# The loop over heads written out in a fused attention and two-MLP kernel

**Trace summary.** How to read it: one execution, slowest core, us unless ns; L and a number is a source line. 1 busy time by engine, 2 the same in 40 slices (tenths; PEclk the granted TensorE clock), 3 DMA queues, 4 the chain that set the end, 5 groups by cost and what they waited for, 6 DMA issues and landing times.

```text
span 884.5 us, 14674 instructions
## 1 busy us (share of the span) xinstructions
PE 845.3 (96%) x4497; PEld 718.8 (81%) x4497; DVE 550.0 (62%) x1118; ACT 339.7 (38%) x624; POOL 84.9 (10%) x98
## 2 busy tenths in 40 slices
PE   2799999899999999999999999999999999999997
PEld 1599899798999978887888888887888788878886
DVE  4776777557777655446766565548666645557664
ACT  3455555455555552223433332224333322223332
POOL 6323222222232000000000000000000000000000
PEclk9999999989999999999999999999999999999999
DMA  6645545335443222221323342222223432222221
GB/s 137 170 106 109 111 89 127 81 81 112 93 83 64 72 73 74 104 83 50 109 100 106 125 141 79 99 71 71 95 95 119 155 107 90 76 71 96 95 95 59
DMA packets 72952, 85.59 MB, mean 97 GB/s; under 512 B 43632, under 2 KB 43728, under 8 KB 72912
## 3 DMA queue, kind: packets, MB, share of 16 engines
q1 hardware_dynamic: 72912, 85.13, 33.8%
HBM read 69.27 MB, written 3.15 MB: 82 GB/s over the span
## 4 chain that ended last, share of the span: by engine, by line
PE 90%; issue 2%; DVE 2%; ACT 2%; POOL 1%; SPq 1%; DMA 0%; DVEq 0%; ACTq 0%; POOLq 0%
PE psum L850 12%; PE psum L968 8%; PE psum L974 8%; PE psum L969 8%; PE psum L986 5%; PE psum L1003 5%; PE psum L987 5%; PE psum L1004 5%; PE psum L992 5%; PE psum L1008 5%; PE psum L898 5%; PE psum L913 4%; PE psum L947 4%; PE psum L948 4%; PE psum L952 4%; PE psum L914 4%
## 5 line engine op out<-in xcount | busy, mean ns | idle before, releaser
L850 PEld LDWEIGHTS psum<-v_rows,p_all 128*128 128x128 f32 x1152 | 155.2, 194 | 4.7 <-issue 4.0
L850 PE MATMUL psum<-v_rows,p_all 128*128 128x65 f32 x1152 | 153.7, 270 | 0.0
L494 ACT ACTIVATE p_all<-psum 128x384 f32<-128x384 f32 x192 | 93.8, 488 | 133.9 <-PE psum L914 132.0
L645 DVE TENSOR_REDUCE m_half<-psum 128x1 f32<-128x384 f32 x192 | 99.3, 550 | 38.2 <-PE psum L898 33.3
L968 PE MATMUL psum<-qkx,wi_hi 128*128 128x512 f32 x288 | 114.3, 397 | 0.0
L969 PE MATMUL psum<-qkx,wi_lo 128*128 128x512 f32 x288 | 114.1, 396 | 0.0
L768 DVE TENSOR_TENSOR raw_a<-gated,psum 128x512 f32<-128x512 f32 x36 | 24.8, 688 | 130.9 <-ACT gated L534 130.9
L455 ACT ACTIVATE wo_hi<-wo_raw 128x512 fp32r<-128x512 f32 x84 | 53.1, 632 | 107.9 <-PE psum L1008 67.3
L898 PE MATMUL psum<-qkx 128*128 128x384 f32 x192 | 69.4, 422 | 21.6 <-DVE m_half L645 14.2
L534 ACT ACTIVATE gated<-psum 128x512 f32<-128x512 f32 x36 | 21.6, 599 | 165.3 <-PE psum L974 165.3
L974 PE MATMUL psum<-qkx,wi_hi 128*128 128x512 f32 x288 | 78.8, 395 | 0.0
(11 more groups left out here) (115 smaller groups left out, 1360.7 us busy)
## 6 DMA issues: line engine op xcount, KB each, us to landing
wo_raw<-w_dram SPq DMA_DIRECT2D x84, 256.0 KB, 3.1
wi_raw<-w_dram SPq DMA_DIRECT2D x36, 512.0 KB, 3.5
wi_raw<-w_dram SPq DMA_DIRECT2D x48, 256.0 KB, 2.6
raw_a<-qk_dram SPq DMA_DIRECT2D x16, 384.0 KB, 4.5
raw_qk<-q_k_dram SPq DMA_DIRECT2D x16, 384.0 KB, 4.3
v_rows<-v_dram SPq DMA_DIRECT2D x16, 192.0 KB, 4.2
qkx<-rows_t SPq DMA_DIRECT2D x64, 48.0 KB, 2.1
qy<-qkx SPq DMA_DIRECT2D x16, 192.0 KB, 2.5
```

What stands on the lines that cost most here:

```text
L645: d.tensor_reduce(m_half[:, t // 2, t % 2:t % 2 + 1], ps_max[t % NM], AX.X, ALU.max).then_inc(max_taken, 1)
L850: last = t.matmul(ps_pv[e][:, j, 0:VW], p_all[u % NP_][:, q], v_rows[x][:, kt, :], start=(kt == 0 and j == 0), stop=False, skip_group_chec ...
```

**Starting point.**

- time, median of 3 runs: 899.76 us (886.83, 899.76, 901.62)
- profiled execution, its own time: 886.22 us
- its span: 884.5 us
- PE busy: 845.3 us, 96%
- DVE busy: 550.0 us, 62%
- ACT busy: 339.7 us, 38%
- POOL busy: 84.9 us, 10%
- share of the ending chain on PE: 90%

**Task.**

```python
q_assign = np.argmax(np.einsum('bhsd,hcd->bhsc', q_n, c_n), axis=-1)   # k_assign alike
mask = q_assign[:, :, :, None] == k_assign[:, :, None, :]
scores = np.where(mask, scale * np.matmul(q, k.transpose(0, 1, 3, 2)), -1000000000.0)
attn = np.exp(scores - np.max(scores, axis=-1, keepdims=True))
x = np.matmul(attn / (np.sum(attn, axis=-1, keepdims=True) + 1e-09), v)
...
xn = x / np.sqrt(np.mean(x * x, axis=-1, keepdims=True) + 1e-06) * rms_g
g = xn @ w_gate
x = (g * (1.0 / (1.0 + np.exp(-g))) * (xn @ w_val)) @ w_out
...
r = np.maximum(x @ w_in, 0.0)
out = (s * (r * r) + b) @ w_out2
```

**Patch.**

`heads` writes out all heads, on every engine that calls it; the hardware loop is gone. The bodies passed to it (`main`) are the same. With constant head numbers, the branches of the bodies that test for an integer head take the same side for heads 4 to 11 as before.

```diff
         def heads(eng, main):
-            for h in range(-3, NX):
-                main(h, h % 2, h % NX)
-            with eng.Fori(1, BH // NX - 1) as i:
-                for x in range(NX):
-                    main(i * NX + x, x % 2, x)
-            for h in range(BH - NX, BH):
+            for h in range(-3, BH):
                 main(h, h % 2, h % NX)
```

**Outcome.** New time over old: 0.9932, so faster.

| | before | heads written out |
|---|---|---|
| time, median | 893.3 us (4 runs, 886.06 to 901.62) | 880.06 us (4 runs, 879.86 to 881.67) |
| ratio | | 0.9932, 95% interval 0.9908 to 0.9956 |
| profiled execution, its span | 884.5 us | 878.3 us |
| mean granted TensorE clock over the span | 0.994 | 0.997 |

The four times of the kernel before scatter over 15 us and its undisturbed runs lie near 886 us, so the ratio, which leaves the disturbed ones out, says 0.7%, and not the 1.5% of the two medians. In 26 further runs, beside the experiments, the kernel before had a median of 887.07 us.

The account below looks back on a forecast made before the run. PE was taken to set the attention's pace at 17.0 us a head; removing the jump's 7.65 us takes 886.22 to about 878.6 us. The forecast was put at 879.5 us, range 874 to 893.

Parts of the forecast that it names:

- The loop costs nothing but its jump: Attention heads: 17 us each inside the loop and written out; removing registers saves nothing, entering and leaving lose nothing visible.
- The jump costs 7.65 us: Jump from head 7 to 8: two heads take 41.61 instead of 33.96 us, 3.30 PE idle, about 4 lower clock.
- The written-out code streams in unnoticed: Four more heads of code cost no time; a second loss of 7.65 us, 907 us, was the strongest way to slower.
- the sum: Span falls by 7.65 us, 884.5 to 876.9 us; an execution like the profiled one from 886.22 to about 878.6 us.
- Faster by over 2%: Whole kernel's time against the median of three timed runs: faster by over 2%, chance 0.52.
- The idea that the highest times were this jump with a longer loss of clock: Slower timed runs, spread 15 us: if from this jump, they vanish; if not, median may stay about 13 us higher, near 892.

Follow-up runs that it names:

- its control: All heads written out on every engine, same three loads cut to one partition each, against the loop on VectorE alone with those loads cut: median 878.78 us, ratio 0.9907.

**Why the time came out right and the forecast of a gain over 2% did not.**

The main cause: the change removed one jump back, VectorE's, from the end of head 7 to the start of head 8 of its hardware loop. In the kernel before, VectorE stood 4.29 us there for its own instruction stream, TensorE waited 3.30 us for VectorE to take its maxima, and TensorE's granted clock then fell from 1.00 to 0.50, its lower level of 1.2 GHz, for about 10 us. Two heads took 41.61 us there and take 33.93 us with all heads written out. In the ending chain of the kernel before, the hole lies between two pieces of line 231, the line of the loop itself; the two stretches below it (busy us of PE, PEld, DVE, ACT, POOL; granted clock; DMA share; GB/s) enclose the time at the lower clock.

```profile
168.23 0.07 DVEq L231
168.30 4.25 issue
172.55 0.09 DVEq L231
...
172.00:174.00 2.00, 0.58 (x2) 0.33 (x3) 1.21 (x3) 0.00 (x0) 0.00 (x0) 1.00 0.01 4
...
184.00:186.00 2.00, 2.00 (x14) 2.00 (x13) 1.19 (x3) 0.49 (x1) 0.00 (x0) 0.85 0.33 49
```

With the loop put back on VectorE alone the kernel took 887.52 us, as before (ratio 1.0004); with the loop on the four other engines and not on VectorE it took 880.09 us (ratio 0.9941).

**The loop costs nothing but its jump: right.** The forecast read 17.0 us a head inside and outside the loop and put no price on register work, though 699 instructions went away (14,674 to 13,975). With four engines in the loop and VectorE out of it, the heads at the jump took 34.07 us.

**The jump costs 7.65 us: right.** The profiled executions show 7.68 us at that place. Their spans differ by only 6.2 us, because the execution after lost the clock once near the start of head 0 (0.50 at 42 to 44 us) and was 1.70 us late from there. That is not the change's doing so far as the runs show: with all heads written out and the loads around 166 us cut, so with the same code near head 0, two of four runs had a mean clock of 1.000, and with only VectorE written out a whole profiled execution had it, in 877.4 us. All four runs of the kernel after itself had 0.996 or 0.997.

**The written-out code streams in unnoticed: right.** No head after shows a hole, and the time of 880.06 us lies 0.6 us from the 879.5 us forecast. That it is so close is partly luck: the sum gave 878.6 us, the forecast stood 0.9 us above it without a stated reason, the execution after lost 1.70 us of its own, and none of its four timed runs was a high one.

**Faster by over 2%, at 0.52: wrong.** This is the step that failed: the forecast took it as likeliest that the high times of the kernel before come from this jump and vanish with it. The sum was 7.65 us of 884.5 us, which is 0.9%, and the measured ratio is 0.9932 (0.9908 to 0.9956). The forecast held its 879.5 us against 899.76 us, the median of three times of which two lay 13 to 15 us over the profiled execution, and so counted a scatter of the base as a gain of the change. In 26 further runs the kernel before had a median of 887.07 us. The idea that the highest times were this jump with a longer loss of clock is not borne out: with VectorE written out and no hole left, two of ten runs took 890.05 and 891.28 us, at mean granted clocks of 0.986 and 0.984 where the profiled one had 1.000. Some 10 us can be lost with the clock and without this jump, then; where they were lost, in those runs or in the 899.76 and 901.62 us of the kernel before, no trace here shows. For the smaller steps the idea fits better. In three profiled executions with VectorE's jump the clock stayed low behind it for about 10, 14 and 17 us, and their mean clocks were 0.994, 0.991 and 0.990; and the 26 further runs of the kernel before took 885.00 to 886.16 us at 0.993 and 0.994, and 889.13 to 889.85 us at 0.990.

**Why VectorE's jump and no other's.** Counted in the trace of the kernel before, with waits and register work, a turn of the loop is 343 instructions on VectorE, 212 on ScalarE, 47 on GpSimd and 81 on the DMA issuing engine. From the branch back to the next instruction pass 4.25 us on VectorE and at most 0.21 us on the other four. ScalarE goes on with the exponentials of head 8 at 168.58 and 169.60 us while VectorE stands. TensorE's turn is longer (624) and it shows no hole of its own either, so length alone does not sort the engines. The Trainium skill, "Runtime: NRT & Kernel Launch", section "Instruction fetch mechanics", says that a taken branch to a target outside the instruction window makes the engine fetch that page by DMA before it goes on, and gives TensorE a store four times the others'. The trace agrees in that VectorE waited 4.29 us for nothing else that the profile shows, and in that an 8 KB DMA packet of the kind "instruction" starts within the hole, 2.3 us after the branch, and VectorE goes on 1.7 us after it landed. The trace does not name the packet's engine, but in the three profiled executions with VectorE written out no 8 KB packet of that kind starts from 161 to 178 us. That the body's length decides which engine has to fetch was not tried, and stays open.

**What the 4.29 us are made of.** 960 KB of loads are issued in the 3 us before the jump. With VectorE alone in the loop it stood 4.75 us with these loads and 2.91 us with them cut to one partition each: in one profiled execution each, the loads lengthen the hole by 1.8 us, and the larger part is there with the DMA engines all but idle. The start of the instruction packet differs by as much: it starts 2.8 us after the branch with the full loads and 1.0 us after it with the small ones. By the medians the time hardly followed, 7.5 us over the kernel without the jump with the full loads and 6.8 us over its control with the small ones; more than half of the cost is not the hole but the clock behind it, which differs from run to run. Runs of the same mean clock, 0.994, differ by 1.6 us, so the shorter hole did pay where the clock was lost equally long. In the profiled executions 3.77 us of 8.75 us lost were idle TensorE with the full loads, and 1.96 us of 9.2 us with the small loads. The Trainium skill, "TensorE: Matmul & The Clock Gate", section "Part 1: The HAM clock gate", says that the array runs at either half or full rate by its activity; the trace agrees, the clock is 0.50 or 1.00 in every 2 us stretch that lies wholly on one side of a change.

**What to carry to other kernels.**

A loop's jump back can show in the trace as one engine standing for nothing, at the turn; look for the turn whose heads take longer than the others, and price it as the wait of the pacing engine plus the stretch at the lower clock behind it, which here was the larger part. Try writing out only the engine that shows the hole: here VectorE alone gave the whole gain, with the four other loops left in. And hold a change against the run whose trace it was summed from: a base whose times scatter by 15 us is no place to find a gain. Where times scatter with the granted clock, compare runs of the same mean clock.

**What the runs showed of the hardware that was not expected.**

- A TensorE idle time of 1.96 us was followed by a fall of the clock to 0.50 that lasted from about 172 us to after 186 us, longer than the one behind 3.30 us of idle time in the kernel before, where the clock was up again by 186 us. In these executions the loss did not shrink with the hole; from run to run of one kernel it varied (mean clocks of 0.990 to 0.996 in the eight fastest runs with the small loads).
- With the DMA engines all but idle (6 GB/s), VectorE's jump still cost it 2.91 us. With 960 KB of loads in flight the instruction packet in the hole started 1.8 us later.
- The jumps back of the four other engines, over turns of 47 to 624 instructions, took at most 0.21 us each and cost nothing that the chain shows.
